# Up to five products without a reader in each of the attention's last six slots, placed ahead of TensorE's waits

## The chip, the cores and the metric

One core of a Trainium2 chip runs the whole program once. The metric is the device time of that execution in microseconds (us); lower is better. TensorE, VectorE (DVE), ScalarE (ACT) and GpSimd (POOL) run side by side and meet only at semaphores; SyncE (SP) issues most of the transfers.

## What is computed

The program chains a delta-rule attention, a top-1 mixture of experts and a soft mixture of experts. The change lies in the first part alone, which for batch 4, 8 heads, 768 positions and head size 48 computes

```python
k_n = k / (norm(k) + 1e-06)
for t in range(S):
    y[:, :, t] = einsum('bhd,bhde->bhe', q[:, :, t], state)
    v_old = einsum('bhde,bhd->bhe', state, k_n[:, :, t])
    state = state + beta[:, :, t] * einsum('bhd,bhe->bhde', k_n[:, :, t], v[:, :, t] - v_old)
```

Then x (3072 tokens of 384 values) goes to one of eight experts (relu(x @ w1[e]) @ w2[e], scaled by two gates), and the result through a soft mixture whose 32 slots feed eight further experts. Everything is float32.

## The kernel before, in words

The recurrence over 768 positions is cut into 12 chunks of 64 positions for each of two pairs of batches, so there are NS = 24 sets, done one after another. A set has 32 heads: they lie as 64-row halves of the partitions, and every product of a set is 16 or 32 small matmuls with tiles of 64x64 or 32x32. A set needs the inverse of a 64x64 triangular matrix per head. GpSimd inverts its diagonal blocks of 16x16 (block_inverse), SyncE carries these through DRAM into the buffer TK, and TensorE joins them to the blocks of 32 (L213, L233).

The work is software-pipelined by hand in "slots" n = 0 to 29 (SLOTS = NS + LC). In slot n, TensorE works on three sets: a = n (scores, L193, and the turning of the next set's keys and queries, L158), b = n - 5 (joining the inverse: L213, L233) and c = n - 6 (the recurrence itself). `stages(n)` gives None for a set outside 0 to 23. So in slots 24 to 29, which the text calls **the tail**, stage a is gone, b is there in 24 to 28 only, and c runs in all six. The attention's block ends when slot 29 is done; then the block `routing` begins with 128x128 transposes (L611).

The order on each engine is the order in which the code stands; nothing is rescheduled. TensorE's order in a tail slot is:

- L174: 32 products of keys and queries with the state ST, into ZS.
- a wait for VectorE's ZB (L362), then L203: 16 products 32x32 into UY.
- L213: 16 products of TK with LP into ET (b).
- a wait for ScalarE's U1 (L307), then L222: 16 products 32x32 into UY.
- a wait for VectorE's EB (L380, L383), then L233: 16 products of EB with TK into ET (b).
- a wait for VectorE's second ZB (L387), then L241: 16 products 32x32 into UY.
- a wait for VectorE's UB (L390), then L252 (outputs, into ZS) and L258 (state update, into UY), 16 products each.

VectorE, in the same order, does L362, L380 and L383, L387, L390, and adds the state (L397). ScalarE copies U1 (L307), W (L316) and the outputs (L321, into x_rows). L174 of the next slot waits for L321 and for the state of the slot before. The trace holds two records for each float32 matmul, so L174 stands there as x64 and the other groups as x32; a transpose has one record.

TS is the PSUM tensor into which stage a writes its turned keys and scores; in the tail nothing writes or reads it. ident is the 128x128 identity, P is 128 and ZC is 192.

Of the kernel before, what the change touches and what calls it, by code (L numbers as in the profile page):

```python
# [21 lines left out]
P = 128  # L22
# [23 lines left out]
def attention(nc, q, k, v, beta, w_gate, w_out_gate, x_rows, ident, wg):  # L46
# [9 lines left out]
    with ExitStack() as ctx:  # L56
# [8 lines left out]
        NS = 2 * CHUNKS  # L65
# [4 lines left out]
        ZC = NPAIR * D  # L70
# [3 lines left out]
        TS, ET, ZS, UY = pair_banks  # L74
# [48 lines left out]
        def at_least(eng, s, n):  # L123
            if n > 0:
                eng.wait_ge(s, n)

        def stages(n):

            return [s if 0 <= s < NS else None for s in (n, n - LB, n - LC)]
# [3 lines left out]
        def half(f):  # L133
            return slice(C * f, C * f + C)

        def quarter(f, b):
            return slice(C * f + C2 * b, C * f + C2 * b + C2)
# [9 lines left out]
        @block.tensor  # L147
        def _(pe):
            pe.wait_ge(s_const, 1)
            pe.wait_ge(s_beta, 64)  # L150
            for m in range(CHUNKS):
                mm = pe.transpose(UY[:, 0, 16 * m:16 * m + 16], bet_row[:, m].rearrange("p f t -> p (f t)"), ident[0:16, 0:16])
            mm.then_inc(s_bt, 1)
            pe.wait_ge(zeroed, 4)

            def turn(w, rows):
                for p in range(NPAIR):
                    mm = pe.transpose(TS[:, w, p * P:(p + 1) * P], rows[:, 2 * p:2 * p + 2].rearrange("p h d -> p (h d)"), ident[:, :])  # L158
                mm.then_inc(pe_tr, 1)

            def turn_keys(s):
                pe.wait_ge(kn_rdy, s // 2 + 1)
                at_least(pe, ev_sc, s)
                turn(0, k_sb[:, s // 2 % K_RING, s % 2])

            def turn_queries(s):
                pe.wait_ge(q_in[s // 2 % 2], 64 * (s // 4 + 1))
                turn(1, q_sb[:, s // 2 % 2, s % 2])

            def state_products(c, w, at, first):  # L170
                for p in range(NPAIR):
                    for g in range(2):
                        for f in range(2):
                            mm = pe.matmul(ZS[half(f), g, at + p * D:at + (p + 1) * D], KQ[half(g), c % RING, w, p, half(f ^ g)],  # L174
                                           ST[half(g), c % 2, f, p], start=first or p == 0, stop=first, skip_group_check=True)
                return mm

            turn_keys(0)
            turn_queries(0)
            pe.wait_ge(bet_rdy, 1)  # L180
            for n in range(SLOTS):
                a, b, c = stages(n)
                if c is not None:
                    at_least(pe, ev_s, c - 1)
                    at_least(pe, ev_y, c)
                    state_products(c, 0, 0, True)
                    state_products(c, 1, ZC, False).then_inc(pe_yi, 1)
                if a is not None:
                    pe.wait_ge(ev_tr, 2 * a + 2)
                    for p in range(NPAIR):  # L190
                        for g in range(2):
                            for r in range(2):
                                mm = pe.matmul(TS[half(r), g, p * P:(p + 1) * P].rearrange("p (w t) -> p w t", w=2),  # L193
                                               KQ[half(g), a % RING, 0, p, half(r)], KQ[half(g), a % RING, :, p, half(r)], start=True, stop=True)
                    mm.then_inc(pe_sc, 1)
                if c is not None:
                    pe.wait_ge(ev_z, c + 1)
                    pe.wait_ge(ev_w, c + 1)
                    at_least(pe, ev_s, c)
                    for p in range(NPAIR):  # L200
                        for g in range(2):
                            for f in range(2):
                                mm = pe.matmul(UY[quarter(f ^ g, 0), g, p * D:(p + 1) * D], W[quarter(f, 0), c % 2, g * NPAIR + p],  # L203
                                               ZB[quarter(f, 0), 0, g * NPAIR + p], start=True, stop=True)
                    mm.then_inc(pe_u1, 1)
                if b is not None:
                    pe.wait_ge(t_in[b // 2 % 2], 16 * (b // 4 + 1))
                    at_least(pe, ev_w, b)
                    for p in range(NPAIR):
                        for g in range(2):  # L210
                            h = g * NPAIR + p
                            for r in range(2):
                                mm = pe.matmul(ET[half(r), 0, h * C2:(h + 1) * C2], LP[half(r), b % RING, 0, h],  # L213
                                               TK[half(r), b // 2 % 2, b % 2, h, 0], start=True, stop=True)
                    mm.then_inc(pe_e, 1)
                if c is not None:
                    pe.wait_ge(ev_u1, c + 1)
                    for p in range(NPAIR):
                        for g in range(2):
                            h = g * NPAIR + p  # L220
                            for f in range(2):
                                mm = pe.matmul(UY[quarter(f, 1), g, p * D:(p + 1) * D], LP[quarter(f ^ g, 0), c % RING, 0, h, C2:C],  # L222
                                               U1[quarter(f ^ g, 0), h], start=True, stop=True)
                    mm.then_inc(pe_r2, 1)
                if a is not None and a + 1 < NS:
                    turn_keys(a + 1)
                if b is not None:
                    pe.wait_ge(ev_e, b + 1)
                    for p in range(NPAIR):
                        for g in range(2):  # L230
                            h = g * NPAIR + p
                            for r in range(2):
                                mm = pe.matmul(ET[half(r ^ g), g, TC + p * C2:TC + (p + 1) * C2], EB[half(r), h].rearrange("p b n -> p (b n)"),  # L233
                                               TK[half(r), b // 2 % 2, b % 2, h, 1], start=True, stop=True)
                    mm.then_inc(pe_t, 1)
                if c is not None:
                    pe.wait_ge(ev_z2, c + 1)
                    for p in range(NPAIR):
                        for g in range(2):
                            for f in range(2):  # L240
                                mm = pe.matmul(UY[quarter(f ^ g, 1), g, p * D:(p + 1) * D], W[quarter(f, 1), c % 2, g * NPAIR + p],  # L241
                                               ZB[quarter(f, 1), 1, g * NPAIR + p], start=True, stop=True)
                    mm.then_inc(pe_u2, 1)
                if a is not None and a + 1 < NS:
                    turn_queries(a + 1)
                if c is not None:
                    pe.wait_ge(ev_ub, c + 1)
                    pe.wait_ge(pe_yi, c + 1)
                    for p in range(NPAIR):
                        for g in range(2):  # L250
                            for f in range(2):
                                mm = pe.matmul(ZS[half(f), g, ZC + p * D:ZC + (p + 1) * D], LP[half(f ^ g), c % RING, 1, g * NPAIR + p],  # L252
                                               UB[half(f ^ g), g * NPAIR + p], start=False, stop=True, skip_group_check=True)
                    mm.then_inc(pe_y, 1)
                    for p in range(NPAIR):
                        for g in range(2):
                            for f in range(2):
                                mm = pe.matmul(UY[half(g), f, ZC + p * D:ZC + (p + 1) * D], k_sb[half(f ^ g), c // 2 % K_RING, c % 2, 2 * p + g],  # L258
                                               UB[half(f ^ g), g * NPAIR + p], start=True, stop=True)
                    mm.then_inc(pe_s, 1)  # L260
# [1023 lines left out]
```

## Time and profile before

| what | us |
|---|---|
| median of 3 runs | 776.71 (776.43, 776.71, 784.35) |
| the profiled execution, its own time | 781.26 |
| span of its trace | 779.5 |
| TensorE busy | 620.8 (80% of the span) |
| slots 24 to 29 in the trace | 265.6 to 327.6 |

The profiled execution lies 4.55 us above the median of the runs. What is outside its span is 1.76 us. Times of rows are counted from the span's start. The mean granted TensorE clock over the span was 0.866 of full speed, where 1.0 is 2.4 GHz and 0.5 is 1.2 GHz; the engine is always at one of these two, so a value between them is a mix over the stretch.

### The profile page before, as it was taken

To read this page: it belongs to the slowest core of one execution; us is meant where nothing else is said; L and a number is where in the kernel's file an instruction comes from. 1 tells how busy PE (TensorE), PEld (TensorE's weight loads), DVE (VectorE), ACT (ScalarE), POOL (GpSimd) and SP (SyncE) were. 2 spreads that over 40 slices of the span, in tenths; PEclk is the share of its full clock that TensorE was granted. 3 is DMA by queue.
4 is the path that set the end of the run, shared out by engine and by line. 5 is a ranking of instruction groups with operands and counts; after the bars stand their busy time and mean duration, and the time that the engine had idled before them with its cause. 6 is when DMAs were issued, how large, how long until landed. Compare 5 with 4: busy or idle time off the path is not lost. (4 is left out here: it accounts for less than half of the span.)

```text
span 779.5 us, 23384 instructions
## 1 busy us (share of the span) xinstructions
PE 620.8 (80%) x10308; PEld 553.1 (71%) x10309; DVE 209.7 (27%) x429; ACT 183.7 (24%) x486; POOL 192.3 (25%) x497
## 2 busy tenths in 40 slices
PE   3548877887898888770059999999999999988963
PEld 3437766767787777660059999999999999975422
DVE  4234453454444323251030000111100000117113
ACT  5534342434343111146020010000000010004102
POOL 3385454455455330106500000000000000012730
PEclk9999897888868655595578999999999999999977
DMA  6877767686766350194374040422404040423976
GB/s 142 126 119 121 113 105 127 112 128 109 108 105 122 58 90 3 41 392 178 123 250 157 0 162 9 152 89 73 161 0 161 0 161 6 156 80 134 396 241 243
DMA packets 225269, 98.49 MB, mean 126 GB/s; under 512 B 194464, under 2 KB 217376, under 8 KB 225184
## 3 DMA queue, kind: packets, MB, share of 16 engines
q1 hardware_dynamic: 197920, 87.36, 42.9%
q10 hardware_dynamic: 24960, 4.72, 3.9%
q0 software_dynamic: 2304, 5.13, 1.8%
q8 instruction: 71, 1.16, 0.6%
q14 instruction: 14, 0.11, 0.0%
HBM read 77.65 MB, written 19.54 MB: 125 GB/s over the span
## 5 line engine op out<-in xcount | busy, mean ns | idle before, releaser
L845 PE MATMUL ebank<-xsT,wb 128*128 x768 | 146.2, 350 | 3.9 <-issue 3.8
L845 PEld LDWEIGHTS ebank<-xsT,wb 128*128 128x128 f32 x768 | 142.6, 192 | 5.4 <-issue 5.1
L853 PE MATMUL ebank<-hT,wb 128*128 128x216 f32 x768 | 142.8, 346 | 0.0
L853 PEld LDWEIGHTS ebank<-hT,wb 128*128 128x128 f32 x768 | 140.3, 190 | 0.0
L891 DVE TENSOR_SCALAR hT<-ebank 128x432 f32<-128x432 f32 x48 | 29.2, 608 | 250.3 <-PE ebank L845 250.3
L1198 POOL MEMSET own<- 128x8 f32 x1 | 0.1, 105 | 312.9 <-POOLq L768 312.9
L868 ACT COPY yT<-ebank 128x432 f32 x16 | 8.3, 521 | 234.3 <-PE ebank L853 234.3
L434 POOL TENSOR_TENSOR inv<-inv,tmp 128x15 f32<-128x15 f32 (+4 forms) x180 | 51.1, 284 | 14.1
L433 POOL TENSOR_TENSOR tmp<-blk,inv 128x15 f32<-128x15 f32 (+4 forms) x180 | 48.5, 269 | 13.3
L281 ACT ACTIVATE MB<-mask,bet 128x64 f32<-128x64 f32 x192 | 48.3, 336 | 0.0
L832 PE MATMUL ebank<-ident,x_rows 128*128 128x128 f32 x72 | 10.7, 318 | 45.9 <-DMA x_rows<-sorted_rows 45.9
L213 PE MATMUL apair<-TK,LP 64*64 64x32 f32 x768 | 33.7, 243 | 16.0 <-DMA TK<-inverse_rows 13.5
L213 PEld LDWEIGHTS apair<-TK,LP 64*64 64x64 f32 x768 | 30.5, 161 | 18.8 <-DMA TK<-inverse_rows 14.8
L832 PEld LDWEIGHTS ebank<-ident,x_rows 128*128 128x128 f32 x72 | 10.0, 168 | 46.9 <-DMA x_rows<-sorted_rows 46.9
L174 PE MATMUL apair<-ST,KQ 64*64 64x48 f32 x1536 | 39.9, 268 | 2.3 <-issue 1.4
L193 PE MATMUL apair<-KQ 64*64 64x128 f32 x768 | 35.7, 326 | 7.1 <-ACT KQ L276 4.1
L174 PEld LDWEIGHTS apair<-ST,KQ 64*64 64x64 f32 x1536 | 36.9, 183 | 3.5 <-issue 3.2
L193 PEld LDWEIGHTS apair<-KQ 64*64 64x64 f32 x768 | 28.9, 167 | 10.4 <-ACT KQ L276 5.4
L158 PE MATMUL apair<-ident,k_sb 128*128 128x128 f32 x96 | 21.6, 364 | 17.1 <-POOL k_sb L412 10.9
L370 DVE TENSOR_TENSOR LP<-apair,MB 128x1024 f32<-128x1024 f32 x24 | 29.4, 1224 | 20.8 <-PE apair L193 20.6
L276 ACT COPY KQ<-apair 128x512 f32<-128x512 f32 x48 | 28.2, 588 | 27.2 <-PE apair L158 27.2
L307 ACT COPY U<-apair 128x384 f32<-128x384 f32 x24 | 11.5, 479 | 88.0 <-PE apair L203 88.0
(211 smaller groups left out, 741.5 us busy)
## 6 DMA issues: line engine op xcount, KB each, us to landing
wb<-in_moe_w SPq DMA_DIRECT2D x26, 1536.0 KB, 10.1
lt_rows<-LP SPq DMA_DIRECT2D x48, 128.0 KB, 4.1
TK<-inverse_rows SPq DMA_DIRECT2D x12, 512.0 KB, 4.7
x_rows<-in_moe_w SPq DMA_DIRECT2D x4, 1536.0 KB, 12.3
x_rows<-sorted_rows SPq DMA_DIRECT2D x4, 1155.0 KB, 10.4
k_sb<-in_k SPq DMA_DIRECT2D x48, 96.0 KB
q_sb<-in_q SPq DMA_DIRECT2D x48, 96.0 KB, 3.3
v_sb<-in_v ACTq DMA_DIRECT2D x24, 192.0 KB, 5.0
```

The lines of the kernel that those rows point to most:

```text
L158: mm = pe.transpose(TS[:, w, p * P:(p + 1) * P], rows[:, 2 * p:2 * p + 2].rearrange("p h d -> p (h d)"), ident[:, :])
L174: mm = pe.matmul(ZS[half(f), g, at + p * D:at + (p + 1) * D], KQ[half(g), c % RING, w, p, half(f ^ g)], ST[half(g), c % 2, f, p], start=fi ...
L193: mm = pe.matmul(TS[half(r), g, p * P:(p + 1) * P].rearrange("p (w t) -> p w t", w=2), KQ[half(g), a % RING, 0, p, half(r)], KQ[half(g), a ...
L213: mm = pe.matmul(ET[half(r), 0, h * C2:(h + 1) * C2], LP[half(r), b % RING, 0, h], TK[half(r), b // 2 % 2, b % 2, h, 0], start=True, stop= ...
L276: act.copy(KQ[:, s % RING, w].rearrange("p q n -> p (q n)"), TS[:, w]).then_inc(ev_tr, 1)
L281: ins = act.activation(MB[:, s % 2, h, 0, :], mask[:, :], ACT.Copy, scale=bet[:, s // 2, h // NPAIR, s % 2, h % NPAIR:h % NPAIR + 1])
L370: dve.tensor_tensor(LP[:, a % RING].rearrange("p w h t -> p h w t"), TS[:, :, :].rearrange("p g (q w t) -> p (g q) w t", q=NPAIR, w=2), MB ...
L433: step(pool.tensor_tensor(x, bc(u[:, j, j + 1:16].unsqueeze(2), [P, *w]), bc(t[:, j, 0:j + 1].unsqueeze(1), [P, *w]), ALU.mult))
L434: step(pool.tensor_tensor(t[:, j + 1:16, 0:j + 1], t[:, j + 1:16, 0:j + 1], x, ALU.subtract))
L845: mm = pe.matmul(bank[b][:, at:at + WIN], wb1[:, half, i, f * P:(f + 1) * P], xsT[:, i, bass.ds(col, WIN)], start=(i == 0), stop=(i == KT ...
L853: mm = pe.matmul(bank[HB + d // PER][:, d % PER * WIN:(d % PER + 1) * WIN], wb2[:, half, f, d * P:(d + 1) * P], hT[:, f, :], start=(f == 0 ...
L891: dve.tensor_scalar(hT[:, at:to].rearrange("p f n -> p (f n)"), bank[b][:, 0:(to - at) * WIN], 0.0, None, ALU.max).then_inc(ev_h[b], 1)
```

## The change

A helper `keep_busy` issues one float32 matmul of the identity with the identity, 128 rows by 128 columns, into 128 columns of TS that nothing reads. It is called ahead of five of TensorE's waits in a slot (all but those of L174 and L213), when n >= NS. Slots 24 to 28 get five products each; slot 29, in which b is None, gets four: 29 in all. No other engine's instructions change, no semaphore is added, and no product of the computation is altered.

```diff
--- before.py
+++ after.py
@@ -167,6 +167,9 @@
                 pe.wait_ge(q_in[s // 2 % 2], 64 * (s // 4 + 1))
                 turn(1, q_sb[:, s // 2 % 2, s % 2])
 
+            def keep_busy(t):
+                pe.matmul(t[:, 1, 2 * ZC:2 * ZC + P], ident[:, :], ident[:, :], start=True, stop=True, skip_group_check=True)
+
             def state_products(c, w, at, first):
                 for p in range(NPAIR):
                     for g in range(2):
@@ -194,6 +197,8 @@
                                                KQ[half(g), a % RING, 0, p, half(r)], KQ[half(g), a % RING, :, p, half(r)], start=True, stop=True)
                     mm.then_inc(pe_sc, 1)
                 if c is not None:
+                    if n >= NS:
+                        keep_busy(TS)
                     pe.wait_ge(ev_z, c + 1)
                     pe.wait_ge(ev_w, c + 1)
                     at_least(pe, ev_s, c)
@@ -214,6 +219,8 @@
                                                TK[half(r), b // 2 % 2, b % 2, h, 0], start=True, stop=True)
                     mm.then_inc(pe_e, 1)
                 if c is not None:
+                    if n >= NS:
+                        keep_busy(TS)
                     pe.wait_ge(ev_u1, c + 1)
                     for p in range(NPAIR):
                         for g in range(2):
@@ -225,6 +232,8 @@
                 if a is not None and a + 1 < NS:
                     turn_keys(a + 1)
                 if b is not None:
+                    if n >= NS:
+                        keep_busy(TS)
                     pe.wait_ge(ev_e, b + 1)
                     for p in range(NPAIR):
                         for g in range(2):
@@ -234,6 +243,8 @@
                                                TK[half(r), b // 2 % 2, b % 2, h, 1], start=True, stop=True)
                     mm.then_inc(pe_t, 1)
                 if c is not None:
+                    if n >= NS:
+                        keep_busy(TS)
                     pe.wait_ge(ev_z2, c + 1)
                     for p in range(NPAIR):
                         for g in range(2):
@@ -244,6 +255,8 @@
                 if a is not None and a + 1 < NS:
                     turn_queries(a + 1)
                 if c is not None:
+                    if n >= NS:
+                        keep_busy(TS)
                     pe.wait_ge(ev_ub, c + 1)
                     pe.wait_ge(pe_yi, c + 1)
                     for p in range(NPAIR):
```

## Rows read from the trace of the kernel before

**Rows 1.** The page, part 2: granted TensorE clock in 40 slices of the span.

```profile
PEclk9999897888868655595578999999999999999977
```

**Rows 2.** Windows, TensorE alone: stretch, length, busy (x matmul records), clock, DMA share, GB/s.

```profile
265.60:276.30 10.70, 9.15 (x297) 0.50 0.53 81
297.70:308.30 10.60, 9.06 (x296) 0.50 0.02 5
308.30:317.60 9.30, 7.45 (x299) 0.68 0.02 4
317.60:327.60 10.00, 6.49 (x232) 0.50 0.01 3
327.70:331.00 3.30, 3.30 (x16) 0.50 0.57 186
```

**Rows 3.** Timeline of slot 27: start, length, engine, line, records, [idle <- releaser].

```profile
297.67 1.96 PE L174 MATMUL apair<-ST,KQ 64*64 64x48 f32 x64
...
300.29 0.86 PE L203 MATMUL apair<-ZB,W 32*32 32x48 f32 x32 [0.67 <-DVE ZB L362]
...
302.94 0.86 PE L222 MATMUL apair<-U,LP 32*32 32x48 f32 x32
...
303.51 0.43 DVE L383 TENSOR_TENSOR EB<-EB,units 128x256 f32<-128x256 f32 x1
303.86 0.55 DVE L387 TENSOR_TENSOR ZB<-ZB,apair 128x384 f32<-128x384 f32 x1
...
303.99 1.08 PE L233 MATMUL apair<-TK,EB 64*64 64x32 f32 x32 [0.20 <-DVE EB L383]
...
305.00 0.86 PE L241 MATMUL apair<-ZB,W 32*32 32x48 f32 x32
...
306.54 1.10 PE L252 MATMUL apair<-UB,LP 64*64 64x48 f32 x32 [0.68 <-DVE UB L390]
...
307.71 0.48 ACT L321 COPY x_rows<-apair 128x384 f32<-128x384 f32 x1 [2.20 <-PE apair L252]
...
308.33 1.96 PE L174 MATMUL apair<-ST,KQ 64*64 64x48 f32 x64
```

**Rows 4.** Timeline of slot 28, the stretch at the full clock.

```profile
310.96 0.54 PE L203 MATMUL apair<-ZB,W 32*32 32x48 f32 x32 [0.67 <-DVE ZB L362]
...
311.43 1.12 PE L213 MATMUL apair<-TK,LP 64*64 64x32 f32 x32
...
312.48 0.54 PE L222 MATMUL apair<-U,LP 32*32 32x48 f32 x32
...
313.54 0.67 PE L233 MATMUL apair<-TK,EB 64*64 64x32 f32 x32 [0.51 <-DVE EB L383]
...
314.14 0.98 PE L241 MATMUL apair<-ZB,W 32*32 32x48 f32 x32
```

**Rows 5.** Timeline of TensorE ahead of the tail, at the full clock.

```profile
239.12 0.29 PE L222 MATMUL apair<-U,LP 32*32 32x48 f32 x8 [0.93 <-issue]
...
243.77 0.45 PE L258 MATMUL apair<-UB,k_sb 64*64 64x48 f32 x17 [1.11 <-issue]
244.04 1.11 PE L174 MATMUL apair<-ST,KQ 64*64 64x48 f32 x64
...
247.80 0.41 PE L203 MATMUL apair<-ZB,W 32*32 32x48 f32 x18 [1.46 <-issue]
...
262.29 0.68 PE L252 MATMUL apair<-UB,LP 64*64 64x48 f32 x32 [0.68 <-DVE UB L390]
```

**Rows 6.** Windows, TensorE alone: expert products of 216 columns, at either clock.

```profile
410.50:416.50 6.00, 6.00 (x17) 0.50 1.04 398
500.00:600.00 100.00, 99.99 (x548) 1.00 0.26 93
```

**Rows 7.** DMA of slot 27: queue, kind, packets, MB, share of 16 engines.

```profile
q8 instruction: 3, 0.05, 1.7%
```

**Rows 8.** Windows, TensorE alone: the stretch with the three stops of rows 5.

```profile
239.10:247.80 8.70, 6.01 (x254) 1.00 0.69 98
```

## Prediction

> **What bounds the kernel now.** I read the clock line of the page first [rows 1], since the change adds work to TensorE alone. What to see: in slices 3 to 13 of 40 (each 19.5 us) it lies at 0.6 to 0.9, both levels by turns; from slice 14 to 17, where the tail lies, at 0.5 or little more. I then cut the tail into its slots [rows 2]. In slots 24 and 27 TensorE works for 9.1 of 10.7 us, at 0.50 throughout; slot 28 shows 0.68, slot 29 again 0.50. The timeline of slot 27 [rows 3] gives its period, L174 to L174: 308.33 - 297.67 = 10.66 us. TensorE idles in three places: 0.67 us ahead of L203, 0.20 us ahead of L233 and 0.68 us ahead of L252, each for VectorE. L222 and L241 start without a wait. The tail is thus bound by TensorE at 1.2 GHz, with a chain through VectorE in three gaps. What follows is serial: the routing begins when the tail ends, and its first window [rows 2] has 16 records in 3.30 us, still at 0.50. So what the tail gains or loses passes on to the end; only the phase of later clock changes can alter it.
>
> **What the clock would give.** Slot 28 ran at 1.0 for a stretch [rows 4]. From L203's start to L222's: 2.65 us at half clock (300.29 to 302.94), 1.52 us at full (310.96 to 312.48). L222 to L233 is 1.05 against 1.06 us, for here the chain L213, L380, L383 decides: EB is late, and TensorE waits 0.51 us instead of 0.20. L233 to L241 is 1.01 against 0.60 us (314.14). L174 is 1.96 us at half clock and 1.11 us at full [rows 5], a difference of 0.85. From L241 to L252, 1.54 us (305.00 to 306.54) become 1.22: the group's own 0.86 becomes 0.54 (as L203's did), the 0.68 us of waiting stays [rows 3, 5]. From L252 to the next L174, 1.79 us become about 1.25: L252 itself takes 0.68 us at full clock [rows 5], then ScalarE's copy L321 takes 0.48 [rows 3], and L174 waits for that, with some 0.1 us of hand-overs. A slot at full clock is 1.78 (L174 and its wait) + 1.52 + 1.06 + 0.60 + 1.22 + 1.25 = 7.43 us, against 10.66.
>
> **What one product costs.** The trace of before has no plain 128x128 product of 128 columns. The nearest row is the experts' product of 216 columns with the same 128x128 weights [rows 6]: 17 records in 6.00 us at half clock, 548 in 100 us at full, so 0.353 and 0.182 us a record. By columns (128/216) and with two records a product: 0.42 us at half clock, 0.22 at full. The upper end takes the record's price without scaling, 0.71 and 0.36, as if loading the weights set the pace; the routing's transposes, which load the same 128x128, show 3.30/16 = 0.21 us a record [rows 2], and twice that is again 0.41. So I take 0.42 and 0.22; the upper end is unlikely. A lower end of nothing holds where a wait covers it.
>
> **Product by product, at half clock.** The one ahead of L203 fits in 0.67 us of waiting, the one ahead of L252 in 0.68: nothing (at 0.71 each would cost 0.04). The one ahead of L222 has no cover: 0.42. The one ahead of L233 has 0.20 of cover, but VectorE's L380 hangs on L213, which is earlier: 0.22. The one ahead of L241 has none: 0.42. Together 1.06 us a slot (2.0 at the upper end). In slot 29 all four have waits to lie in: nothing.
>
> **At full clock.** The products ahead of L222 and L233 (0.44) both lie in the 0.51 us that TensorE waits for EB: nothing. The one ahead of L241 costs 0.22, unless VectorE's L387, 0.55 us long and done some 0.9 us after L383 starts, ends after L233 anyway; by rows 4 it does not. A slot is 7.43 + 0.22 = 7.65 us.
>
> **Does the clock rise?** This step decides, and the rows bear on it only indirectly. In the tail TensorE never idles for more than 0.68 us inside slots 24 to 28, and stays at 1.2 GHz [rows 2, 3]. Two things did precede a rise. In the slots before 24 the clock rose again and again [rows 1]; such a slot differs from one of the tail by eight 128x128 transposes (L158) and 16 products of 128 columns (L193). And in slot 28 the clock was up when L203 started at 310.96, right after L252, L258 and L174, the groups with 64x64 tiles, had run without a break; nowhere in the tail did it rise behind the 32x32 groups. What the change adds is of the first kind, 128x128: three beside the 32x32 groups, two beside L252 and L174. I expect a rise within the first or second tail slot, and that it holds, since each slot then packs the same work into less time. The Trainium skill, TensorE: Matmul & The Clock Gate (HAM oscillation), lays a fall of the clock to long waits between the engine's bursts. The trace disagrees for this tail: its longest wait is 0.68 us, and the clock is 0.50 [rows 2, 3]. By that rule alone the tail would have stood at full clock already and there would be nothing to win.
>
> **The sum, against the profiled execution (781.26).** Slot 24 stays at half clock and pays 1.06: +1.1. Slot 25 keeps a slow L174 and is fast from L203: 10.66 - 0.85 - 7.65 = -2.2. Slots 26 and 27: 3.0 each, -6.0. Slot 28 was 9.25 us already (308.33 to 317.6 [rows 2]): -1.6. Slot 29, 10.0 us: L174 0.85, three 32x32 groups of 0.32, and some 0.4 from L252 and L258: -2.2. Sum -10.9. The routing's first 16 transposes start at full clock: about -0.5.
>
> Against this stands the supply of instructions. Ahead of the tail, at full clock, TensorE stops three times with nothing to wait for but "issue", 0.93, 1.11 and 1.46 us [rows 5]. From 239.12 to 243.77 the timeline holds 127 records, and from there to 247.80 another 127: 4.65 and 4.03 us, though the work needs 3.5 and 2.6. I read this as instructions arriving in pieces of about 127 records. In slot 27 queue q8 brought three packets of them, with the DMA engines otherwise idle (share 0.02) [rows 2, 7]; at the three stops they were not (0.69) [rows 8]. A tail slot with products has 288 + 10 records, 2.35 such pieces; at 7.65 us one piece must come every 3.26 us. At 4.03 to 4.65 it would be 9.5 to 10.9 us a slot. With idle DMA the only evidence is slot 28, where the 128 records of L203, L213, L222 and L233 passed in 3.18 us, 310.96 to 314.14, without such a stop [rows 4]. I charge 0.5 us a slot, five slots: +2.3. Result -9.1, or 772.2 us for the profiled execution.
>
> **From there to the median.** The profiled execution is 4.55 us above the median and the runs differ by 8 us. In slots before the tail the clock switches often [rows 1], and how often it is low there differs by chance; the tail at half clock should be in all runs. Taking nearly the whole gain from the median, 776.71 - 8.4 gives **768.3 us**. This kernel's measurement tells about 1% (7.8 us) from no change.
>
> **The rivals.**
> (1) The clock rises late, or falls again on the way. A slot at half clock with its products takes 10.66 + 1.06 = 11.72 us, 4.1 more than one at full; one and a half such slots more than I reckon with make 768.3 + 6.1 = 774.4. For it: slot 28 fell back to half clock after one stretch [rows 2].
> (2) Instructions come no faster than ahead of the tail. Then slots take 9.5 us, 1.85 more than 7.65, in four and a half slots 8.3 instead of the 2.3 charged: 768.3 + 6.0 = 774.3. For it the three stops of rows 5; against it the idle DMA of rows 2.
> (3) Slower: the clock stays at 1.2 GHz, since nothing in the trace shows five products enough. The products without cover cost 1.06 in each of slots 24 to 28: 776.71 + 5.3 = 782, up to 787 at the upper end. Full clock in 1.3 slots would pay for all products (5.3/4.1), so it decides where less than that is gained. The skill's rule on waits leads here too: waits of under 0.7 us would not be what holds the clock down, so filling them would raise nothing.
> (4) The products do not lie where they should: TensorE runs them in program order and no wait stands ahead of them, so I give this nothing.
>
> **How the numbers follow.** The clock rises early and holds, instructions cost under 1 us a slot: 0.62, with 764.5 to 772. Rivals 1 and 2 together: 0.23, 771 to 777. Rival 3: 0.13, 781 to 787. The remaining 0.02 are surprises below. The range **764 to 778** holds all but rival 3 and the edges. Faster by over 1% means under 768.9: somewhat over half of the first case, 0.35, the surprises' 0.02, and 0.08 for a kernel before that comes out higher than 776.71 when measured again, as two of its four known times did: 0.45. Slower by over 1% means above 784.5: 0.05, the upper part of rival 3. Within 1%: 0.50.
>
> **What the profile after would show.** TensorE's clock at 1.00 from slot 25 on, with periods of 7.6 to 8.2 us; 58 records of the added line at about 0.11 us apart where it is fast; the wait ahead of L233 shrunk, those ahead of L203 and L252 by one product; stops for "issue" of under 0.5 us. The routing should begin 8 to 11 us earlier, at 317 to 320. If it begins later than 327.7, the clock step was wrong; if the clock is at 1.0 and the slots still take 9 us, the supply of instructions was. A shift of the main slots' clock phase, of several us either way, could hide all of it in a single run.

## The result, and the profile after

| | before | after |
|---|---|---|
| median of 20 runs | 778.52 us (774.48 to 784.35) | 776.8 us (770.34 to 787.51) |
| profiled execution, span | 781.26, 779.5 | 779.34, 777.6 |
| tail, from slot 24's first L174 to the routing's first transpose | 62.2 | 57.9 |

The change makes the kernel a little faster: the ratio to before is **0.9947** (95% interval 0.9924 to 0.997), some 4 us, where 8.4 us (1.1%) were forecast. The ratios leave out executions that took over 1.5% longer than the fastest of their kernel, which are four of the 20 after the change and none of those before; with all of them the medians lie 1.7 us apart and the means 2.0 us, so that the size of this small gain is less certain than the interval says. In after.py the lines of TensorE's groups are L177 (was L174), L208 (L203), L218 (L213), L229 (L222), L242 (L233), L252 (L241), L265 (L252) and L271 (L258); the added product is L171.

The page's clock line after the change, to lay beside that of before [rows 1]; slices 15 to 17, in which the tail lies, stood at 5 and now stand at 7, 8 and 8:

```profile
PEclk9999677789797878895579999999999999999977
```

The slots of the tail, TensorE alone, against [rows 2]: stretch, length, busy (x records), clock, DMA share, GB/s. The last row is the start of the routing.

```profile
267.90:280.60 12.70, 12.70 (x311) 0.50 0.47 72
280.60:289.20 8.60, 7.92 (x306) 0.95 0.54 73
289.30:299.90 10.60, 9.62 (x298) 0.78 0.29 57
300.00:309.00 9.00, 8.34 (x306) 0.89 0.01 4
309.00:317.40 8.40, 7.66 (x298) 1.00 0.02 4
317.40:325.70 8.30, 6.50 (x232) 0.80 0.02 4
325.80:329.00 3.20, 3.20 (x15) 0.50 0.57 164
```

Slot 24 is at half clock and takes 12.7 us instead of 10.8. Slot 25 is fast (8.6 us). In slot 26 the clock falls again (0.78), and its 10.7 us are no better than before. Slots 27 and 28 are fast, slot 29 loses the clock at its end, and the routing starts at 0.50 as it did before. One slot at full clock, slot 28, TensorE alone, against [rows 3, 4]:

```profile
309.03 1.28 PE L177 MATMUL apair<-ST,KQ 64*64 64x48 f32 x64 [0.22 <-ACT x_rows L334]
310.24 0.49 PE L171 MATMUL apair<-ident 128*128 128x128 f32 x2
310.97 0.54 PE L208 MATMUL apair<-ZB,W 32*32 32x48 f32 x32 [0.24 <-DVE ZB L375]
311.44 1.12 PE L218 MATMUL apair<-TK,LP 64*64 64x32 f32 x32
312.49 0.49 PE L171 MATMUL apair<-ident 128*128 128x128 f32 x2
312.91 0.54 PE L229 MATMUL apair<-U,LP 32*32 32x48 f32 x32
313.38 0.49 PE L171 MATMUL apair<-ident 128*128 128x128 f32 x2
313.80 0.67 PE L242 MATMUL apair<-TK,EB 64*64 64x32 f32 x32
314.40 0.49 PE L171 MATMUL apair<-ident 128*128 128x128 f32 x2
314.82 0.54 PE L252 MATMUL apair<-ZB,W 32*32 32x48 f32 x32
315.29 0.49 PE L171 MATMUL apair<-ident 128*128 128x128 f32 x2
316.04 0.68 PE L265 MATMUL apair<-UB,LP 64*64 64x48 f32 x32 [0.26 <-DVE UB L403]
...
317.41 1.22 PE L177 MATMUL apair<-ST,KQ 64*64 64x48 f32 x64 [0.22 <-ACT x_rows L334]
```

The groups take what the prediction read from slot 28 of before (0.54, 1.12 and 0.67 us). The product does not: from the start of L171 to the start of what follows it is 312.91 - 312.49 = 0.42 us, 0.42 again ahead of L242 and ahead of L252, where 0.22 was forecast. The two ahead of L229 and L242 (L222 and L233 of before) take 0.84 us together, more than EB's lateness covers: from L208 to L242 it is 2.83 us (310.97 to 313.80), against 2.58 from L203 to L233 without products [rows 4]. The one ahead of L252 (L241 of before) costs all of its 0.42. So the products cost a fast slot 0.25 + 0.42 = 0.67 us, where 0.22 was forecast. Slot 28 lasts 8.38 us (309.03 to 317.41), against 7.65 forecast. The next rows show a product at half clock, in slot 24, and the one stop marked "issue" in the tail of this trace:

```profile
276.55 0.79 PE L171 MATMUL apair<-ident 128*128 128x128 f32 x2
277.27 0.86 PE L252 MATMUL apair<-ZB,W 32*32 32x48 f32 x32
...
290.39 1.02 PE L177 MATMUL apair<-ST,KQ 64*64 64x48 f32 x54 [0.74 <-issue]
```

A product is 0.72 us there (276.55 to 277.27), where 0.42 was forecast.

### The profile page after: what moved, and what is told of

Read it like the earlier page. It is cut to its first block and busy times, and to the rows that moved or that the text cites. A ratio compares the mean times of both kernels' runs of the same rounds, so it can differ in the third digit from the quotient of the medians.

```text
span 777.6 us, 23500 instructions
## 1 busy us (share of the span) xinstructions
PE 626.7 (81%) x10366; PEld 554.0 (71%) x10367; DVE 209.8 (27%) x429; ACT 183.7 (24%) x486; POOL 193.0 (25%) x497
## 5 line engine op out<-in xcount | busy, mean ns | idle before, releaser
L845 PE MATMUL ebank<-ident,x_rows 128*128 128x128 f32 x72 | 10.7, 321 | 45.5 <-DMA x_rows<-sorted_rows 45.5
L177 PE MATMUL apair<-ST,KQ 64*64 64x48 f32 x1536 | 38.1, 254 | 8.7 <-issue 6.2
L845 PEld LDWEIGHTS ebank<-ident,x_rows 128*128 128x128 f32 x72 | 10.2, 170 | 46.3 <-DMA x_rows<-sorted_rows 46.2
L218 PE MATMUL apair<-TK,LP 64*64 64x32 f32 x768 | 31.8, 236 | 14.0 <-DMA TK<-inverse_rows 12.0
L177 PEld LDWEIGHTS apair<-ST,KQ 64*64 64x64 f32 x1536 | 34.6, 169 | 11.2 <-issue 11.0
L218 PEld LDWEIGHTS apair<-TK,LP 64*64 64x64 f32 x768 | 28.7, 153 | 16.7 <-DMA TK<-inverse_rows 13.3
L440 POOL TENSOR_TENSOR inv<-i 128x256 f32<-128x256 f32 x12 | 7.4, 613 | 101.9 <-DMA blk<-lt_rows 101.9
```

## Experiments

A **visit** is one place in a slot where full-size products stand among the small ones. The tail is measured in each kernel's trace from the first product of slot 24 to the first transpose of the routing; it was 62.2 us at a granted clock of 0.53 before. All ratios are to the kernel before, timed beside each version. When the clock rises and falls differs from execution to execution, so a single trace of a tail is good to about 3 us. The mean granted clock of the whole execution is known for every timed run, and is the steadier witness: it was 0.861 to 0.863 in the four sets of runs of the kernel before (101 in all), and 0.882 with the change (20 runs).

**Is it the tail of the kernel, or of one execution?** The kernel before, unchanged:

> The kernel before once more. If the tail at half clock is a property of the kernel and not of that one execution, the clock is at 0.5 for 50 us or more of the tail, which takes 59 to 62.5 us.

Tail 62.1 us, each slot within 0.05 us of the first trace's. The stretch as a window, TensorE alone:

```profile
268.10:330.20 62.10, 50.49 (x1678) 0.53 0.23 36
```

And the change, unchanged, twice more:

> The changed kernel once more, for a second trace. If the fall of the clock in slot 26 was chance it comes elsewhere or not at all: tail 55 to 61 us; in every case the clock rises within slot 24 or 25, and a product takes 0.72 and 0.42 us from its start to the next group's.

> The changed kernel a third time, timed beside the next one. Two traces of it gave tails of 57.9 and 63.3 us. If the step that failed is mostly the price of a product, its clock varies but its tail at full clock keeps slots of 8.4 to 8.6 us; if it is mostly the clock, tails differ by the number of slots at half clock (12.6 us each). Time ratio to the kernel before 0.993 to 0.997.

```profile
262.80:275.50 12.70, 12.70 (x311) 0.50 0.47 72
275.50:288.00 12.50, 12.50 (x306) 0.50 0.54 93
288.10:296.70 8.60, 7.87 (x306) 0.95 0.05 7
296.70:305.20 8.50, 7.86 (x298) 1.00 0.02 4
305.30:316.80 11.50, 10.63 (x298) 0.68 0.01 3
```

In this second trace two slots of 12.7 and 12.6 us passed at half clock before the clock rose, in slot 26 and not in 24 or 25, and in slot 28 it fell again: tail 63.3 us, more than before the change. The third: 58.4 us, clock 0.83, stops for "issue" of 0.63, 0.35 and 0.63 us; timed, 0.9939 (0.9902 to 0.9977). At full clock the slots are 8.4 to 8.6 us in the first two traces and 8.8 and 8.9 in the third; at half clock they are 12.6 to 12.7. So both terms are there: the price of a product lengthens each slot, and the number of slots wholly at half clock varies from none (the third) to two (the second).

**Does anything that fills the waits raise the clock?** The same five products, small:

```diff
-                pe.matmul(t[:, 1, 2 * ZC:2 * ZC + P], ident[:, :], ident[:, :], start=True, stop=True, skip_group_check=True)
+                pe.matmul(t[0:32, 1, 2 * ZC:2 * ZC + P], ident[0:32, 0:32], ident[0:32, :], start=True, stop=True, skip_group_check=True)
```

> The five products stay in their places, but use 32 of the 128 rows and 32 of the 128 columns of weights; 128 columns still stream. Theory A (what is added must be large on the array, as its position behind the 64x64 groups suggested): granted clock in the tail 0.50 to 0.6 as before, tail 62 to 65 us. Rival C (only that TensorE's waits are filled matters, whatever fills them): the clock rises in slot 24 or 25 as with the full products, tail 54 to 58 us.

```profile
269.20:332.50 63.30, 58.61 (x1735) 0.53 0.22 35
```

TensorE is busy for 58.61 of 63.3 us, a slightly larger share than with the change (52.88 of 57.8), and the clock is 0.53 as before; ratio 1.0025 (0.9993 to 1.0058). Nor is this one trace by chance: over the eleven timed runs the clock of the whole execution was 0.863, where the kernel before had 0.862 beside it. Filling the waits with small products did not raise the clock. It is the full-size ones that did. The small ones differ from them in both rows and columns of weights, and which of the two counts was not tried.

**Where do they have to stand, and what does each place cost?** Two kernels leave part of them out. The first drops the calls ahead of L222 and L241, where TensorE doesn't wait; the second keeps only these two.

> Only the three products ahead of L203, L233 and L252 stay, where TensorE waits anyway; those ahead of L222 and L241 go. Theory A (a product costs 0.72 us at half clock and 0.42 at full, as the trace of the change shows, and the two without cover are what ate the gain): a slot at full clock takes 7.4 to 7.7 us instead of 8.4, and if the clock is up as long as with five the tail (L174 of slot 24 to the routing) takes 54 us instead of 57.9. Theory B (all five are needed to hold the clock up): the tail is mostly at half clock, with 0.6 us a slot on top of before: 62 to 66 us.

> Only the two products ahead of L222 and L241 stay, where TensorE does not wait. Theory A: at half clock they cost 1.44 us a slot, and two are worth less than five, so the clock rises late or for one slot: tail 62 to 68 us. Theory B (the clock needs any added full-size work, and two do it as well): clock up for four slots, 8.4 us each, tail 57 to 59.

The three with cover: tail 57.0 us where theory A wanted 54, clock 0.74, ratio 0.9961 (0.993 to 0.9993), not to be told from the change's with three fifths of its products. The two without: tail 63.7 us, clock 0.61, ratio 0.9991 (0.9958 to 1.0023). The clock is up less often with fewer products (0.875 and 0.866 over the whole execution, against 0.882), and the two without cover cost what they gave.

**What is the price made of?** Transposes of the identity, which have one record, and products of 64 columns:

```diff
-                pe.matmul(t[:, 1, 2 * ZC:2 * ZC + P], ident[:, :], ident[:, :], start=True, stop=True, skip_group_check=True)
+                pe.transpose(t[:, 1, 2 * ZC:2 * ZC + P], ident[:, :], ident[:, :])
```

> Each product becomes a 128x128 transpose of the identity: one record instead of two. Theory A (the price is loading 128 weights plus streaming, twice a product): a transpose costs half, some 0.36 us at half clock and 0.21 at full, a slot at full clock 7.6 us. If the clock rises as with products the tail is 54 us; if half the added work is too little it stays at 0.50 and the tail is 62 plus 5 times 0.7: 65 us. Rival D (the price is a fixed cost of a lone instruction group): a transpose costs the same 0.42 at full clock.

```diff
-                pe.matmul(t[:, 1, 2 * ZC:2 * ZC + P], ident[:, :], ident[:, :], start=True, stop=True, skip_group_check=True)
+                pe.matmul(t[:, 1, 2 * ZC:2 * ZC + 64], ident[:, :], ident[:, 0:64], start=True, stop=True, skip_group_check=True)
```

> Each product streams 64 columns instead of 128, with the same 128x128 weights. Theory A (price: a fixed 0.1 us and, for each of two records, loading 128 and streaming its columns one after the other): 0.31 us from its start to the next group's at full clock, 0.53 at half clock. Rival F (the price is streaming alone, as I scaled it from the experts' products): half of 0.42 and of 0.72, so 0.21 and 0.36. The clock: with less added it falls more often than with the change; tail 57 to 61 us.

The transposes, at half clock and at full:

```profile
302.67 0.47 PE L171 MATMUL apair<-ident 128*128 128x128 f32 x1
303.07 0.86 PE L252 MATMUL apair<-ZB,W 32*32 32x48 f32 x32
...
310.56 0.33 PE L171 MATMUL apair<-ident 128*128 128x128 f32 x1
310.82 0.54 PE L229 MATMUL apair<-U,LP 32*32 32x48 f32 x32
```

0.40 us at half clock, 0.26 at full: cheaper than a product, but more than half of it at either clock. Tail 62.0 us, clock 0.61, ratio 0.9998 (0.9973 to 1.0023). With 64 columns a product took 0.62 and 0.37 us: half the columns save only 0.10 and 0.05. Both of my formulas missed, 0.53 and 0.31 as well as 0.36 and 0.21. Most of a lone product's price does not depend on its columns. The tail with 64 columns was 63.3 us at 0.64, longer than the 57 to 61 expected.

The next ones put several products in one visit (`times` calls the product so often). The first of them has two ahead of L203, one ahead of L233 and two ahead of L252; the calls ahead of L222 and L241 are gone, at places that the excerpt does not show:

```diff
+            def keep_busy(t, times=1):
+                for _ in range(times):
...
                     if n >= NS:
-                        keep_busy(TS)
+                        keep_busy(TS, 2)
                     pe.wait_ge(ev_z, c + 1)
...
                     if n >= NS:
                         keep_busy(TS)
                     pe.wait_ge(ev_e, b + 1)
...
                     if n >= NS:
-                        keep_busy(TS)
+                        keep_busy(TS, 2)
                     pe.wait_ge(ev_ub, c + 1)
```

> Again five products a slot, but two ahead of L203, one ahead of L233, two ahead of L252, none ahead of L222 and L241. Theory A (the clock goes by how much is added, the price by the cover): full clock as with the change, a slot at full clock loses 0.17 us in each of the two double places (0.84 against 0.67 of waiting) instead of some 0.75 in all, so 8.0 us instead of 8.4; a slot at half clock costs 12.7. Tail 54 to 56.5 us if the clock falls once on the way. Theory B (the products must be spread, beside the 32x32 groups, to hold the clock): the clock falls in each slot around L203 to L241 and the tail is 59 to 62 us.

Ratio 0.992 (0.9887 to 0.9953), tail 58.5 us, clock 0.79. The tail missed its forecast of 54 to 56.5 us; it holds stops for "issue" of 1.07 and 0.79 us in slot 26, 0.68 in slot 28 and 0.50 in slot 29. A visit of two took 1.15 us at half clock, one 0.72: the second product costs 0.43. All five in one place, ahead of L252:

> All five products ahead of L252. Theory G: at half clock 0.72 + 4 x 0.43 = 2.4 us from L241's end to L252, 1.76 more than the wait, at full clock 0.42 + 4 x 0.22 = 1.3, 0.63 more; a slot at full clock 8.1 us, against 8.4 with the change. The clock: 57 to 60 us of tail if one dense place holds it as well as five spread ones. Rival F (each product has the same price wherever it stands): 5 x 0.72 = 3.6 us and 5 x 0.42 = 2.1, a slot at full clock 8.9 us.

Visits of five in its trace (x10 records), first at half clock, then at full. L178, L207 and L258 are here what L174, L203 and L252 were before:

```profile
278.68 2.50 PE L172 MATMUL apair<-ident 128*128 128x128 f32 x10
281.11 0.86 PE L258 MATMUL apair<-UB,LP 64*64 64x48 f32 x32
...
292.17 1.15 PE L178 MATMUL apair<-ST,KQ 64*64 64x48 f32 x64
293.99 0.54 PE L207 MATMUL apair<-ZB,W 32*32 32x48 f32 x32 [0.67 <-DVE ZB L368]
...
297.64 1.38 PE L172 MATMUL apair<-ident 128*128 128x128 f32 x10
298.95 0.68 PE L258 MATMUL apair<-UB,LP 64*64 64x48 f32 x32
...
300.32 1.15 PE L178 MATMUL apair<-ST,KQ 64*64 64x48 f32 x64 [0.22 <-ACT x_rows L327]
```

281.11 - 278.68 = 2.43 us and 298.95 - 297.64 = 1.31 us, as expected to 0.03. The clock in the tail was 0.72, the tail 62.3 us, longer than the 57 to 60 expected; ratio 0.9931 (0.9889 to 0.9973), so that this one trace looks worse than the timed runs. The rest of this slot has no product and runs at full clock, so it also gives the two parts of a slot that the prediction had to put together from pieces: 1.82 us from L178 to L207 (forecast 1.78) and 1.37 from L258 to the next L178 (forecast 1.25).

The price is thus **0.29 + 0.43 n** at half clock and **0.20 + 0.22 n** at full for a visit of n products: 0.72 and 0.42 for one, 1.15 for two, 1.58 and 0.86 for three (in the version of three and three, further down), 2.43 and 1.31 for five. The second term is what the prediction had scaled from the experts' products; the first it didn't have.

The 0.64 us that this gives for a visit of two at full clock was not measured by itself, as both such places have a wait behind the visit.

**The version that follows from it.** Two visits of two, ahead of L203 and L252, none elsewhere: at full clock 0.64 us against 0.67 of waiting.

```diff
                     if n >= NS:
-                        keep_busy(TS)
+                        keep_busy(TS, 2)
                     pe.wait_ge(ev_z, c + 1)
...
                 if c is not None:
-                    if n >= NS:
-                        keep_busy(TS)
                     pe.wait_ge(ev_u1, c + 1)
...
                 if b is not None:
-                    if n >= NS:
-                        keep_busy(TS)
                     pe.wait_ge(ev_e, b + 1)
...
                 if c is not None:
-                    if n >= NS:
-                        keep_busy(TS)
                     pe.wait_ge(ev_z2, c + 1)
...
                     if n >= NS:
-                        keep_busy(TS)
+                        keep_busy(TS, 2)
                     pe.wait_ge(ev_ub, c + 1)
```

> Four products a slot, two ahead of L203 and two ahead of L252, none elsewhere. By the regrouped run a product costs 0.43 us at half clock and 0.22 at full behind another one, and 0.3 and 0.2 us more for entering and leaving full-size work among the small tiles. Theory G (entering is the price, so few, long visits under cover are best): a visit of two is 0.64 us at full clock, inside the 0.67 us of waiting, and a slot without stops for instructions takes 7.5 us; at half clock 10.7 + 0.95 = 11.6. If the clock is up as long as with five (all but 24 us of the tail) the tail is 53 to 56 us, ratio 0.990 to 0.993. Rival H (five are needed): up for half the tail only, 58 to 61 us, ratio 0.995 to 1.0.

> The two-and-two kernel once more, on the same chip as the change. Theory G (a visit of two under cover costs nothing at full clock and 0.95 us a slot at half): tail 54 to 59 us, some 2.5 us less than the change's, ratio 0.989 to 0.993. Rival: its first timing was luck and it equals the change, 0.994 to 0.996.

```profile
289.52 0.54 PE L228 MATMUL apair<-U,LP 32*32 32x48 f32 x32
290.58 0.67 PE L239 MATMUL apair<-TK,EB 64*64 64x32 f32 x32 [0.51 <-DVE EB L391]
291.18 0.54 PE L247 MATMUL apair<-ZB,W 32*32 32x48 f32 x32
291.65 0.71 PE L172 MATMUL apair<-ident 128*128 128x128 f32 x4
292.40 0.68 PE L260 MATMUL apair<-UB,LP 64*64 64x48 f32 x32
292.90 0.98 PE L266 MATMUL apair<-UB,k_sb 64*64 64x48 f32 x32
293.77 1.15 PE L178 MATMUL apair<-ST,KQ 64*64 64x48 f32 x64
294.85 0.71 PE L172 MATMUL apair<-ident 128*128 128x128 f32 x4
295.59 0.54 PE L209 MATMUL apair<-ZB,W 32*32 32x48 f32 x32
```

From L247 to L260 (L241 and L252 before), with the visit of two between them, it is 1.22 us (291.18 to 292.40), which is what was forecast for a slot without products. From L178 to L209 (L174 and L203 before) it is 1.82 us (293.77 to 295.59), as in the trace above, where no product stood there. At full clock both visits thus cost nothing. Ratios 0.9911 (0.9874 to 0.9948) and 0.9908 (0.9873 to 0.9943), against the change's 0.9939 timed beside the second: about 0.3% better, with intervals that overlap. Tails 55.6 and 57.0 us, clock 0.79 and 0.80. Its medians were 774.04 and 777.2 us, where the kernel before stood at 783.04 and 781.93, and the change, beside the second, at 778.43. The gain over the kernel before is clear; that over the change is likely but not shown.

**Can the clock be held?** Three products in each of the two places, and products from slot 23 on. Of the two kernels that begin in slot 23, the first adds there one ahead of L233 and two ahead of L252 to the regrouped version, the second one each ahead of L233, L241 and L252 to the change. The calls there stand behind a wait for the eviction of the last scores from TS.

> Three products ahead of L203 and three ahead of L252. A visit of three is 0.86 us at full clock (0.19 past the wait) and 1.58 at half (0.9 past). Theory I (four are too few to keep the clock up through the small groups from L203 to L241, six in the same places are enough): clock at 1.0 from slot 25 to the end, slots of 7.9 us, tail 51 to 54. Rival J (where they stand decides, and between the two places the clock falls whatever their number): it falls once or twice as with four, half-clock slots of 12.5 us, tail 57 to 61.

> As the regrouped one, and slot 23 gets three more products, one ahead of L233 and two ahead of L252, behind a wait for the scores' eviction that is over by then. Theory A (the tail opens at half clock because slot 23 has lost its transposes, and pays 2 us for the products of a slow slot 24): the clock stays up or comes back one slot earlier, slot 24 takes 8.5 to 10 us instead of 12.7, tail 51 to 54 us. Rival E (it opens at half clock because TensorE stops for instructions at that place, 1.7 us before and 1.2 us after the change): slot 24 is at half clock all the same, tail as the regrouped one's.

```diff
-                    if n >= NS:
+                    if n >= NS - 1:
+                        pe.wait_ge(ev_sc, NS)
                         keep_busy(TS)
                     pe.wait_ge(ev_e, b + 1)
```

> The change as it is, and three products in slot 23, ahead of L233, L241 and L252. Theory A: slot 24 at 9 to 10.5 us instead of 12.7, tail 54 to 56 us. Rival E: slot 24 at half clock again, tail 57 to 59 us, its start 0.5 to 1 us later.

Three and three: tail 58.3 us, clock 0.82, ratio 0.9951 (0.9904 to 0.9998). After it rose in slot 25 the clock was low for only 3.4 us in slot 26 and then from 323.6 on, so it held better than with four in two visits. Yet from slot 25 on its slots took 8.5 to 10.2 us where 7.9 were expected, with 2.9 us of stops for "issue" in the tail; the two traces of two and two have 1.5 and 3.3 us of them. Neither theory I nor J is borne out in full: the clock can be held up longer, and what it gives goes to the next bound. From slot 23 on with the regrouped products the clock was up as slot 24 began, and stood at 0.88 over the tail, the highest of all; yet slot 24 took 12.1 us, for TensorE stopped for 1.75 us until 270.46, and the clock fell 0.5 us later. Its stops add up to 4.5 us, the tail is 57.0 us where theory A wanted 51 to 54, and the ratio is 0.9935 (0.9905 to 0.9966). The change with three products in slot 23 had slots of 12.1 and 12.6 us and a tail of 62.8 us in its one trace, with a stop of 1.40 us at 268.62 and the clock low from 270.2 to 290.7. Neither theory A nor E: the clock came up for slot 24, as A wanted, and was lost again behind a stop. The rows from the first of the two:

```profile
267.52 0.71 PE L172 MATMUL apair<-ident 128*128 128x128 f32 x4
268.26 0.46 PE L209 MATMUL apair<-ZB,W 32*32 32x48 f32 x24
270.46 0.29 PE L209 MATMUL apair<-ZB,W 32*32 32x48 f32 x8 [1.75 <-issue]
```

## Where the prediction failed, and where it held

Two steps failed: what a product costs, and that the clock holds once it is up.

**The clock rises, and with it the groups: right, with a reserve.** In the three traces of the change it rose as slot 25 began, as slot 26 began, and in the third it was up when slot 24 began; with small products it stayed at 0.53. The groups at full clock took what was read from the one fast stretch of before.

**What one product costs: this step failed.** It put a product at "0.42 us at half clock, 0.22 at full" by scaling rows of the experts' products, where one full-size product follows another. That is what a further product in a visit costs (0.43, 0.22). A lone one among the groups of small tiles costs 0.72 and 0.42, as much as the 0.71 and more than the 0.36 of the upper end, which was called unlikely. The cover then runs out: products cost a slot 0.67 us at full clock instead of 0.22, and some 1.9 at half clock instead of 1.06. The slot at full clock is 8.38 us instead of 7.65, the slot at half clock 12.6 to 12.7 instead of 11.72.

**That the clock holds: failed too.** "I expect a rise within the first or second tail slot, and that it holds" was wrong in its second half in each trace: falls in slots 26 and 29, in 28 and 29, and in 25, 28 and 29; in the second trace the first half was wrong as well. By its share of the missing time this step weighs more than the price (below).

**Instructions: rightly read, and charged too much for this change.** Charged 2.3 us; the stops in the three tails are 0.74, 0.63 and 1.61. The reading itself is borne out: in every trace the stops marked "issue" in and just ahead of the tail stand 127 records apart, or a multiple of that to one record. It can also bind in the tail, with the DMA engines nearly idle (share 0.02). In the third trace of the change 254 records lie between the stops that end at 293.87 and 301.70, 3.9 us for each 127 at a clock of 1.00. In the regrouped kernel it is again 3.9 (305.95 to 313.77), and in the one with products from slot 23 on 4.0 and 3.9 (303.33 to 307.32 to 319.06). At 3.9 us a piece, a slot of 298 records would take some 9.2 us (an estimate from these rows), near rival 2's 9.5. It does not bind at once, for slot 28 above passed in 8.38 us without a stop, 3.6 for each 127 records. That the change met little of it because its clock was seldom up for long fits the stops of 3.0 us in the regrouped kernel and 4.5 in the one with the clock up most.

**The shares.** The tail was forecast at 62.2 - 10.9 + 2.3 = 53.6 us and is 59.9 in the mean of three traces (57.9, 63.3, 58.4), 6.3 more. The price of the products accounts for 0.45 in each of slots 25 to 28 and 0.9 in slot 24, 2.7. A slot without products at full clock is 7.58 us instead of 7.43, for the two parts named above came out 0.04 and 0.12 longer: 0.6 in four slots. The stops give back 1.3. The other 4.3 us are put down to the clock, as what is left: one slot at half clock with its products instead of at full. The routing's 0.5 didn't come, since the clock was low again when it began.

The tails' mean gain is 2.3 us, and the timed gain lies between the 1.7 and 4.1 us given with the result. Nothing outside the tail needs to help. By the mean clocks of the whole execution, some 32 us less were spent at half clock with the change (an estimate: twice 0.138 of 779 us against twice 0.118 of 777), and the tails alone account for 31 (58.7 us at half clock before, 27.8 in the mean of three after).

**The rivals.** Rival 1 (rises late or falls) happened, together with a price that no rival had joined to a rising clock; rival 2 (instructions) held where the clock was up longest. Rival 3 (the clock stays down) did not come, but the second trace, with two slots at half clock, ended its tail above the kernel before. The range, 764 to 778, took in the time, but the forecast was twice the gain.

**The rule weighed.** The page TensorE: Matmul & The Clock Gate of the Trainium skill (HAM oscillation) lays the fall of the clock to long waits. The small-product kernel, busy for 58.6 of 63.3 us at 0.53 with no wait above 0.6 us, speaks against that as the only cause, as the trace of before did. Behind the stops of 1.75 and 1.40 us the clock did fall, 0.5 and 1.6 us after they ended, but two such falls don't show that a stop was the cause. In the trace of before the order was the other way: the clock fell at 262.9, while TensorE worked, and the stop of 1.72 us began 0.2 us later. Why the clock falls in the tail once it is up stays open.

## What to carry to other kernels

Price an inserted piece of work by a row in which it stands alone among its new neighbours, not by rows of its own kind in a row: here the first one cost nearly twice the next. Put such fillers in few places, each sized to the wait that covers it (two places gave 0.3% over five here, within the noise), and read that wait at the clock that you expect to reach. What makes TensorE faster may hand the bound to the supply of its instructions, so take the time from one stop for "issue" to the next, and the records between them, as the fastest pace before a gain of the clock is booked.

## What the runs showed of the hardware

- Between groups of 64x64 and 32x32 products, a visit of n full-size float32 products (128x128 weights, 128 columns) costs 0.29 + 0.43 n us at 1.2 GHz and 0.20 + 0.22 n us at 2.4 GHz. Halving the columns of a lone product took 14% and 12% off (0.72 to 0.62, 0.42 to 0.37).
- A tail of small-tile groups at 0.53 of the full clock stayed there when its waits were filled with 32x32 products (TensorE busy 58.6 of 63.3 us). With full-size ones it ran at 0.61 with two a slot, 0.74 with three, 0.79 and 0.80 with four, 0.69 to 0.83 with five in five places, 0.82 with six.
- TensorE stopped in the tail for up to 1.75 us with nothing to wait for that the profile shows, at places 127 records apart or a multiple of that. From stop to stop at full clock 127 records, most of small tiles, took 3.7 to 4.0 us with the DMA engines nearly idle (share 0.02). There were no such stops in the tail of before, 0.6 to 1.6 us with the change, 1.5 and 3.3 in the two traces of two and two, and 2.9 to 4.5 in those of three and three, regrouped, and regrouped from slot 23 on, with the clock at 0.79 to 0.88.
